# Alternating sparse attention with the gate products of a gated feed-forward layer

## The edit

The attention of two tiles (256 tokens) now alternates with the gate products of the two tiles before them: after each of the 12 gate steps of a group, each engine does one piece of the next group's attention. The dense layer runs in 6 groups of two tiles. The gate and value weights are loaded and split anew for each group (four raw buffers, three for the high parts); the low parts are made on GpSimd, in place of the raw ones. The output weights are loaded and split once and stay on chip; the products of a group are kept for all 12 slices (`ah`, `al`), and the output matmuls follow at the group's end. Keys are kept turned for both batches (`kT`), two heads per transpose, and GpSimd copies each tile's band of them to `kw`. The softmax weights are normalised before they are turned, and the attention output comes out of the matmul already turned, so that it is split from PSUM without a transpose. Key and value rows are loaded with 256 bytes per piece instead of 512. The router's products of a tile run inside the next group's output matmuls. Only the parts that differ most are shown.

```diff
+            def load_chunk(src, b, c, arrived):
+                chunk = src[b, :, c * CHT:(c + 1) * CHT, :].rearrange("h (p j) d -> j p h d", j=J)
+                for j in range(J):
+                    sp.dma_start(rows_in[:, c, j, :, :], chunk[j]).then_inc(arrived, 16)
...
+            def load_gates(p):
+                need(sp, gv_done, p - RAWS + 1)
+                cols = slice(p % FT * P, (p % FT + 1) * P)
+                for part, src in enumerate((w_gate, w_val)):
+                    sp.dma_start(graw[:, p % RAWS, part, :].rearrange("p (t n) -> p t n", t=KT),
+                                 src[:, cols].rearrange("(t p) n -> p t n", p=P)).then_inc(g_in[p % RAWS], 16)
...
+            def low_gates(p):
+                pool.wait_ge(gh_done, p + 1)
+                pool.tensor_tensor(gl[:, p % RAWS, :, :], graw[:, p % RAWS, :, :],
+                                   gh[:, p % HIGHS, :, :].bitcast(F32), ALU.subtract).then_inc(gl_done, 1)
...
             def values(t, g):
                 n = G * t + g
...
                 for h in range(HG):
-                    for a in range(A):
-                        qs = slice(a * HALF, (a + 1) * HALF)
-                        mm = pe.matmul(ps[qs, PV_B, h * VD:(h + 1) * VD], pT[:, g, h, qs],
-                                       vw[0:SC, A * (t % TPB) + a, HG * g + h, :], start=True, stop=True)
+                    for half in range(A):
+                        qs = slice(half * HALF, (half + 1) * HALF)
+                        at = h // 2 * P + half * HALF
+                        mm = pe.matmul(ps[h % 2 * D:(h % 2 + 1) * D, PV_B, at:at + HALF],
+                                       vw[0:SC, A * (t % CT) + half, HG * g + h, :], pT[:, g, h, qs],
+                                       start=True, stop=True)
                 mm.then_inc(pv_done, 1)
```

The order on TensorE, by gate step `i` of group `d`, and the groups:

```diff
+            def attend(d, i):
+                t = CT * d + 2
+                if i == 0:
+                    turn_q(t)
+                if i == 1:
+                    scores(t, 0)
+                if i == 2:
+                    turn_q(t + 1)
+                if i == 3:
+                    scores(t, 1)
+                if i == 4:
+                    turn_weights(t, 0)
+                if i == 5:
+                    values(t, 0)
+                    scores(t + 1, 0)
+                if i == 6:
+                    turn_weights(t, 1)
+                if i == 7:
+                    values(t, 1)
+                    scores(t + 1, 1)
+                if i == 8:
+                    turn_weights(t + 1, 0)
+                if i == 9:
+                    values(t + 1, 0)
+                if i == 10:
+                    turn_weights(t + 1, 1)
+                if i == 11:
+                    values(t + 1, 1)
...
+            for d in range(GROUPS):
+                for f in range(FT):
+                    gates(d, f)
+                    if d < GROUPS - 1:
+                        attend(d, f)
+                for i in range(3 * CT):
+                    project(d, i // 3, i % 3)
+                    if d == 0:
+                        turn_k(TPB + i)
                     else:
+                        route_before(d, i)
```

A gate step on ScalarE, the new `normalise` on VectorE, and the order on VectorE:

```diff
+            def gated(d, f):
+                p, use = FT * d + f, (FT + CT) * d + f
+                act.wait_ge(gv_done, p + 1)
+                act.activation(th[:, :], ps[:, use % GATE_BANKS, 0:CH], ACT.Tanh, scale=0.5).then_inc(tanh_done, 1)
+                if p + HIGHS < FT * GROUPS:
+                    high_gates(p + HIGHS)
+                act.wait_ge(a_done, p + 1)
+                act.activation(ah[:, f, :], a[:, :], ACT.Copy).then_inc(a_high, 1)
...
+            def normalise(t, g):
                 n = G * t + g
+                dve.wait_ge(exp_done, n + 1)
+                dve.tensor_reduce(den[:, :], sc[:, g, :, :], AX_X, ALU.add).then_inc(den_done, 1)
+                dve.wait_ge(den_done, n + 1)
+                dve.tensor_scalar(den1[:, :], den[:, :], 1e-9, None, ALU.add).then_inc(den_added, 1)
+                dve.wait_ge(den_added, n + 1)
+                dve.reciprocal(rden[:, :], den1[:, :]).then_inc(rden_done, 1)
+                dve.wait_ge(rden_done, n + 1)
+                dve.tensor_tensor(sc[:, g, :, :], sc[:, g, :, :], rden[:, :].unsqueeze(2).to_broadcast([P, HG, SC]),
+                                  ALU.mult).then_inc(p_ready, 1)
...
+            for d in range(GROUPS):
+                for f in range(FT):
+                    products(d, f)
+                    if d < GROUPS - 1:
+                        attend(d, f)
+                    low_products(d, f)
+                    if d < GROUPS - 1:
+                        attend_late(d, f)
...
```

More of the change, by code:

```diff
@@ L82, in sparse_attention_moe, with turns @@
     PIECES = WE // PIECE
[L83 to L87, removed]
-    assert HB == 2 and SLOTS % 2 == 1 and E % 2 == 0 and PIECES % STAGES == 0
[L94 to L121, removed]
+    STAGES = RAWS
+    assert D * 2 == P and DM == H * D == BANK and TPB == 6 and CHUNKS * QUAD <= P and J * CHUNKS == TPB
+    assert FT == 12 and KT * QUAD == P and 2 * E <= QUAD and PIECE == 2 * BANK and FT * GROUPS % RAWS == 0
+    assert HB == 2 and SLOTS % 2 == 1 and E % 2 == 0 and PIECES % STAGES == 0
+    TURN_NO = {}
+    def turns(*names):
+        for name in names:
+            TURN_NO[name] = len(TURN_NO)
+    turns(*(("k", n) for n in range(TPB)), ("q", 0), ("sum", 0), ("q", 1))
+    for d in range(GROUPS):
+        if d < GROUPS - 1:
+            turns(("q", CT * d + 2), ("q", CT * d + 3))
+        if d == 0:
+            turns(*(("k", TPB + n) for n in range(TPB)))
+        else:
+            turns(("x2", CT * d - 2), ("lg", CT * d - 2), ("x2", CT * d - 1), ("lg", CT * d - 1))
+        if d == 1:
+            turns(("sum", 1))
+    turns(("x2", NT - 2), ("lg", NT - 2), ("x2", NT - 1), ("lg", NT - 1))
     STEP_SH, STEP_OH, STEP_Z, STEP_SEL = 2, 6, 8, 34
@@ new lines, in sparse_attention_moe, with size_of, region, sb @@
+        ctx.enter_context(nc.sbuf_tensor("arena", [P, ARENA // 4], F32))
+        def size_of(shape, dt):
+            size = 2 if dt == BF16 else 4
+            for n in shape[1:]:
+                size *= n
+            return (size + 31) // 32 * 32
+        def region(at, limit):
+            end = [at]
+            def sb(name, shape, dt=F32):
+                lo = end[0]
+                end[0] = lo + size_of(shape, dt)
+                assert end[0] <= limit, (name, end[0], limit)
+                return nc.alloc_sbuf_tensor_at(name, shape, dt, offset=ARENA_AT + lo)
+            return sb, end
@@ new lines, in sparse_attention_moe @@
+        wol = wol("wol", [P, FT, DM], F32R)
+        ah = sb("ah", [P, FT, CH], F32R)
+        al = sb("al", [P, FT, CH], F32R)
+        GATES_AT = end[0]
+        xTh = sb("xTh", [P, 2, KT, CH], F32R)
+        xTl = sb("xTl", [P, 2, KT, CH], F32R)
+        gh = sb("gh", [P, HIGHS, 2, DM], F32R)
+        GATES_END = end[0]
+        th = sb("th", [P, CH])
+        u = sb("u", [P, CH])
+        a = sb("a", [P, CH])
+        x2 = sb("x2", [P, CT, DM])
+        x2T = sb("x2T", [P, KT, P])
+        parts = sb("parts", [P, P])
@@ L471, in load_piece @@
                 sp.dma_start(dst, src).then_inc(st_in[r], 16)
-            for m in range(STAGES):
-                load_piece(0, m, 0)
-            for b in range(B):
-                with sp.Fori(1 if b == 0 else 0, FT // 2) as j:
-                    for r in range(2):
-                        need(sp, w_split, 3 * (FT * b + 2 * j + r - 1))
-                        load_w(r, (2 * j + r) * P)
+            for c in range(CHUNKS):
+                load_k(0, c)
+            load_q(0)
+            sp.wait_ge(cleared, 1)
@@ L483, in _ @@
+            load_bands(0)
+            load_q(1)
+            for c in range(CHUNKS):
+                load_v(0, c)
+            load_bands(1)
+            load_gates(0)
+            load_gates(1)
+            load_q(2)
+            place_sums(0)
+            load_gates(2)
+            load_gates(3)
+            load_out(0)
+            load_q(3)
+            load_out(1)
+            load_bands(2)
+            load_out(2)
+            load_bands(3)
             for r, ap in enumerate((r_gate, r_scale)):
-                if r == 0:
-                    sp.wait_ge(wr_cleared, 1)
+                sp.wait_ge(wr_cleared, 1)
@@ L573, in _, with bands @@
-            pool.wait_ge(turn_emptied, TURNS)
+            def bands(t):
+                b, slot = t // TPB, t % CT
+                pool.wait_ge(ks_ready, CHUNKS * (b + 1))
+                need(pool, s_ready, G * (t - CT + 1))
+                for half in range(A):
+                    lo = t % TPB * P + half * HALF
+                    pool.tensor_copy(kw[:, slot, :, half, NBLK:SC], kT[:, b, :, lo:lo + BAND]).then_inc(kw_ready, 1)
+                for half in range(A):
+                    pool.tensor_copy(kw[:, slot, :, half, 0:NBLK], ksum[:, b, :, :]).then_inc(kw_ready, 1)
@@ L580, in _ @@
```

(200 more changed lines are left out.)

937 lines of the change are left out of this document (355 added, 582 removed).

## The program it belongs to

```python
# 1: attention over a band of |i - j| < 16 and over 24 block summaries (block = 32)
k_sum = k.reshape(B, H, nb, block, D).max(axis=3)
v_sum = v.reshape(B, H, nb, block, D).mean(axis=3)
scores_l = scale * np.matmul(q, k.transpose(0, 1, 3, 2))
mask_l = np.abs(pos[:, None] - pos[None, :]) < window
scores_s = scale * np.einsum('bhsd,bhnd->bhsn', q, k_sum) + np.log(block)
scores_all = np.concatenate([np.where(mask_l, scores_l, -1e9), scores_s], axis=-1)
a = np.exp(scores_all - np.max(scores_all, axis=-1, keepdims=True))
a = a / (np.sum(a, axis=-1, keepdims=True) + 1e-09)
x = np.matmul(a, np.concatenate([v, v_sum], axis=2))      # -> 1536 x 512
# 2: dense gated layer, 512 -> 1536 -> 512
g = x @ w_gate
x = (g * (1 / (1 + np.exp(-g))) * (x @ w_val)) @ w_out
# 3: each token goes to one of 8 experts (512 -> 1024 -> 512), scaled by two gates
e_idx = np.argmax(x @ w_router, axis=1)
out[mask_e] = gate_w * eom * (np.maximum(x[mask_e] @ w1[e], 0) @ w2[e])
```

## Where the time went without the edit

| | before |
|---|---|
| median of 3 runs | 644.6 us (635.23 to 645.79) |
| the profiled execution's own time | 635.27 us |
| its span in the profile | 633.4 us |
| TensorE matmul busy | 597.0 us (94%) |
| VectorE busy | 275.3 us (43%) |
| ScalarE busy | 234.1 us (37%) |
| GpSimd busy | 127.5 us (20%) |
| moved by DMA | 57.65 MB, 91 GB/s on average |

### One profiled run, no edit

The page is one execution under the profiler, slowest core; times in us unless marked ns, Lnnn a source line. Parts: engine busy times, 40 slices in busy tenths (PEclk is TensorE's granted clock), DMA queues, the critical chain, the costliest instruction groups (busy, mean ns, idle before and its releaser), DMA issues.

```text
span 633.4 us, 12052 instructions
## 1 busy us (share of the span) xinstructions
PE 597.0 (94%) x4317; PEld 513.3 (81%) x4318; DVE 275.3 (43%) x570; ACT 234.1 (37%) x514; POOL 127.5 (20%) x141
## 2 busy tenths in 40 slices
PE   8979869999999999999999999998599999999994
PEld 5656547899999999999999999986578888888883
DVE  1447758544444444464444444457774005600000
ACT  3446647433233333323323332335033443343441
POOL 3002225410000000000000000003335444555352
PEclk9999989999999999999999999997799999999998
DMA  9489773253111221113111314024265114210110
GB/s 236 79 156 218 145 156 82 73 162 99 51 50 50 82 67 50 50 52 100 51 50 52 97 50 151 0 99 134 73 227 199 50 34 149 67 50 33 50 37 32
DMA packets 82889, 57.65 MB, mean 91 GB/s; under 512 B 34407, under 2 KB 71271, under 8 KB 82856
## 3 DMA queue, kind: packets, MB, share of 16 engines
q1 hardware_dynamic: 80536, 49.87, 29.7%
q0 software_dynamic: 2320, 7.34, 3.6%
HBM read 49.71 MB, written 6.55 MB: 89 GB/s over the span
## 4 chain that ended last, share of the span: by engine, by line
PE 86%; DVE 5%; issue 3%; ACT 2%; DMA 2%; POOL 0%; ACTq 0%; DVEq 0%; POOLq 0%
PE ps L834 11%; PE ps L836 11%; PE ps L835 11%; PE ps L976 8%; PE ps L977 8%; PE ps L978 8%; PE ps L850 5%; PE ps L851 5%; PE ps L849 5%; PE ps L727 4%; PE ps L999 2%; PE ps L681 1%; PE ps L714 1%; DMA qraw<-in_q 1%; DVE sc L1309 1%
## 5 line engine op out<-in xcount | busy, mean ns | idle before, releaser
L834 PE MATMUL ps<-xTh,wh 128*128 128x256 f32 x576 | 163.1, 283 | 0.0
L835 PE MATMUL ps<-xTl,wh 128*128 128x256 f32 x576 | 163.0, 283 | 0.0
L836 PE MATMUL ps<-xTh,wl 128*128 128x256 f32 x576 | 163.0, 283 | 0.0
L834 PEld LDWEIGHTS ps<-xTh,wh 128*128 128x128 f32 x576 | 110.3, 191 | 3.2
L835 PEld LDWEIGHTS ps<-xTl,wh 128*128 128x128 f32 x576 | 110.3, 191 | 3.0
L836 PEld LDWEIGHTS ps<-xTh,wl 128*128 128x128 f32 x576 | 110.6, 192 | 0.0
L1384 DVE SCALAR_TENSOR_TENSOR u<-th,ps 128x256 f32<-128x256 f32 x72 | 30.3, 420 | 111.3 <-ACT th L1156 111.3
L1156 ACT ACTIVATE th<-ps 128x256 f32<-128x256 f32 x72 | 27.6, 383 | 135.9 <-PE ps L836 135.9
L607 POOL TENSOR_TENSOR ringl<-staged,ringh 128x1024 fp32r<-128x1024 f32 x3 | 7.1, 2355 | 309.5 <-ACT ringh L1204 309.4
L849 PE MATMUL ps<-wh,ah 128*128 128x512 f32 x144 | 56.7, 394 | 0.5 <-DVE al L1390 0.5
L851 PE MATMUL ps<-wh,al 128*128 128x512 f32 x144 | 57.0, 396 | 0.0
(11 more groups left out here) (182 smaller groups left out, 942.5 us busy)
## 6 DMA issues: line engine op xcount, KB each, us to landing
staged<-in_moe_w SPq DMA_DIRECT2D x24, 512.0 KB, 4.1
wraw<-in_moe_w_gate SPq DMA_DIRECT2D x24, 256.0 KB, 3.1
wraw<-in_moe_w_val SPq DMA_DIRECT2D x24, 256.0 KB, 3.4
wraw<-in_moe_w_out SPq DMA_DIRECT2D x24, 256.0 KB, 3.5
vw<-in_v SPq DMA_DIRECT2D x20, 192.0 KB, 5.3
kraw<-in_k SPq DMA_DIRECT2D x6, 512.0 KB, 5.1
qraw<-in_q SPq DMA_DIRECT2D x12, 256.0 KB, 6.0
vraw<-in_v SPq DMA_DIRECT2D x6, 512.0 KB, 6.7
```

Source lines behind the costliest of these rows:

```text
L834: pe.matmul(o, wh[:, r, part, col], xTh[:, t, tok], start=(t == 0), stop=False)
L835: pe.matmul(o, wh[:, r, part, col], xTl[:, t, tok], start=False, stop=False)
L836: mm = pe.matmul(o, wl[:, r, part, col], xTh[:, t, tok], start=False, stop=(t == KT - 1))
```

## Forecast, written ahead of the run

TensorE was taken to bound the kernel; 633 - 37 (gain) + 14 (first two tiles alone) + 12 (stalls) = 622 us profiled, about 10 us more for the median: 632 us, range 612 to 660 us.

## Measured

The kernel now needs 8.2% more time.

The changed kernel takes 691.85 us (median of 4 runs, 689.74 to 695.47) against 645.19 us for the kernel before (median of 4, 635.23 to 646.35). It is slower by about 47 us in the medians, and by a ratio of 1.082 with a 95% interval of 1.066 to 1.098. One thing is needed to read these numbers: the kernel before has two kinds of execution, near 635 and near 645 us; its median is of the longer kind, the ratio is taken with its executions of 635.23 and 644.6 us, and its profile (span 633.4 us) is of the shorter kind, so that the span of the changed kernel, 691.3 us, is longer by 57.9 us.

What follows compares the result with a forecast made beforehand.

Steps and rivals of the forecast that it cites:

- What bounds the kernel: Whole kernel: TensorE bounds it, busy 150.0 of 150 us in the dense part, 43.3 of 50 and 46.5 of 55 in attention.
- 15 us of idle time to win back: Attention part: interleaving with gate products can win back TensorE's idle time there, some 15 us.
- The work removed: Transposes: none of the attention output (6 us saved), half of each key transpose (8 us first, 8 us in second batch).
- The failed step: Gate steps: ScalarE waiting for weight transfers and VectorE behind GpSimd's low parts cost 12 us together, about 2 us per group.
- The strongest case against the forecast: Waits of VectorE and ScalarE: 0.6 us in each of 72 gate steps, 43 us, kernel 663 us; slower by over 2%: 0.20.
- a gain of 23 us: Whole kernel: 37 us gain less 14 us loss for the first two tiles, if nothing else stalls.
- 633 - 37 + 14 = 610 us: Profiled execution before, less the 37 us gain, plus 14 us for the first two tiles, without the 12 us of stalls.
- The weight transfers: Gate weights come six times instead of twice, queued with query loads; ScalarE waits in order; part of the 12 us.
- The gain of the interleaving: Attention alternating with gate products: about 37 us gain, from 15 us of TensorE idle time and removed transposes.
- 10 us for the median of before: Added to the 622 us for the profiled execution, since the median of before stands about 10 us above its profiled one.
- the 14 us for these two tiles: First two tiles: running alone at their latencies and waiting for value sums behind 256-byte transfers loses 14 us.

## Afterwards

### Why the prediction was wrong

The forecast was 632 us in a range of 612 to 660 us, most likely faster; the time is 691.85 us against 645.19 us before, slower by 47 us. For the profiled execution 622 us were forecast and 691.3 us measured, 69.3 us more. The main cause is contention between GpSimd and VectorE in SBUF: without it the kernel took 644.54 us, 47.3 us less.

**What bounds the kernel: right for before, but carried over to after too easily.** TensorE was taken to be the bound, with 15 us of idle time to win back in the attention part. With the change its idle time went from 36.4 to 94.7 us. The split of the weights, on GpSimd, now runs beside VectorE's work on the softmax weights, for which TensorE waits, in one program order per engine.

**The work removed: nearly right.** The forecast took off 22 us for transposes that fall away. The first query transpose starts at 12.05 instead of 19.42 us, 7.4 us earlier where 8 were estimated. In the variant without contention (zeros in place of the low parts of the gate weights) and with the softmax weights normalised earlier, TensorE is busy for 580.4 us, 16.6 us less than before. In the changed kernel itself nothing of it is seen (596.6 against 597.0 us): its mean granted clock is 0.940 against 0.981 before, and the same matmuls take longer.

**The failed step: 12 us for the waits on GpSimd and on the weight transfers together.** The mechanism was named, with a VectorE operation of before that took 2.34 us beside GpSimd's, but its price was 12 us in all. Measured, the contention alone costs 47 us: with GpSimd's subtraction replaced by a memset, and nothing else altered, the kernel took 644.54 us instead of 691.85 us, and its span fell by 50.7 us, from 691.3 to 640.6 us. This is the main cause, though not all of the loss: 640.6 us are still 7.2 us above the span of before. What happens is this: GpSimd subtracts 1024 elements per partition in 2.43 us, 72 times. VectorE's `al`, the subtraction that gives the low part of the gated products in each gate step, waits for the end of it (1.64 us instead of 0.42 us on average, and in 64 of 72 steps it ended 0.27 to 0.29 us behind GpSimd's). A few times the normalisation behind it waits for the next one (3 of 24 operations on four elements took 1.40 to 2.00 us instead of 0.17). TensorE waits up to 5.0 us for the normalised softmax weights, 46.1 us in 19 places between 53 and 405 us. The two meet in nearly every step and not at random: GpSimd's subtraction starts when ScalarE has made the high part of the gate weights, and ScalarE's next operation makes the high part `ah` for which `al` waits. That much could be read from the program; 72 x 1.22 us, as measured, are 88 us more on VectorE. The strongest case against the forecast had 0.6 us per step, 43 us, which is close to the 47 us of the contention; it ended at 663 us since it kept a gain of 23 us of which 3 us came.

**The rest of the miss, in spans.** Of the 69.3 us, 38.7 are contention beyond the 12 us (50.7 - 12). Another 10.8 us are the place of the normalisation in VectorE's order (from 640.6 to 629.8 us when the softmax weights are normalised at the start of the step, beside zeros for the low parts). The last 19.8 us are gain that did not come: with both hindrances gone 633 - 37 + 14 = 610 us were forecast and 629.8 us measured. The parts overlap, since the same change of order won 28 us while the contention was there.

That the length of one instruction counts was shown by cutting GpSimd's subtraction in eight: with more GpSimd time in sum (271.4 against 175.0 us) `al` fell to 0.508 us and the kernel took 652.38 us (one run). With the subtraction moved to VectorE, behind the weights in its order, `al` took 0.423 us and the kernel 652.69 us, although VectorE was busy for 331.2 us, nearly as long as in the changed kernel (344.7 us). The page "SBUF — State Buffer" of the Trainium skill states in its section "Who interferes with whom" that a VectorE instruction with two SBUF inputs contends with a GpSimd instruction that reads SBUF, not with one that only writes it. It calls the contention an exclusive lock. The traces agree: `al` ended at 300.22 us behind a subtraction that ended at 299.94 us, and took 0.423 us on average where GpSimd only filled with zeros. The section also names copies, casts and `tensor_scalar` in a two-port mode as operations that can contend, and a reduction as one that does not on trn2. The trace bears this out for `tensor_scalar` (2.00 us for four elements per partition beside a subtraction, 0.17 us alone) and for reductions (0.65 us in all 18 cases beside one); no run here shows it for copies and casts.

**The weight transfers: a small part of the term.** The transfers of the gate weights were forecast to delay ScalarE, and did so by 9.9 us in 16 places, but only one piece of 3.91 us of the chain that ended last, from 53 to 480 us, is theirs. With zeros in place of GpSimd's subtraction they come forward: ScalarE waits 21.2 us in 33 places, and 5.4% of the chain is theirs, though time on the chain is not time that would be saved. What they cost was not isolated by a run.

**The order as a term of its own: missing.** With the contention removed, 15.3 us of TensorE's waits for the softmax weights stay, and normalising them at the start of VectorE's step instead of its end then brought the time from 644.54 to 631.58 us (one run). With the contention present the same change of order brought it from 691.85 to 663.98 us. The forecast had no term for this: TensorE asks for the result of the normalisation only one gate step later.

**The gain of the interleaving: most of it did not come.** The variant without contention and with the better order took 631.58 us. That this is the forecast of 632 us is a coincidence, since the forecast holds 12 us of stalls that this variant does not have, and 10 us for the median of before; in like terms its span is 629.8 us where 610 us were forecast, and 3.6 us below the 633.4 us of before, with the low parts of the gate weights left out. TensorE's idle time, of which 15 us were to be won back, is 49.4 us in it against 36.4 us before. Where it lies can be read from the traces: behind the first 53 us the alternating part is nearly full (TensorE idle for 9.0 of 332 us, clock 0.99), but in the first 53 us, where the first two tiles run alone, it is idle for 19.3 us at a mean clock of 0.71, where the kernel before had 6.4 us and 1.00. So the 14 us for these two tiles look too small, but no run isolates them. In the changed kernel it is the same: 18.7 us idle at a clock of 0.73, and the first gate product at 49.42 us. A version that does the whole computation and gains was not run; the two that do it with less contention, the subtraction cut in eight and the subtraction on VectorE, took 652.38 and 652.69 us.

### What to carry to other kernels

Before an idle GpSimd is given work on SBUF, look at the VectorE operations that will run beside it: here a `tensor_tensor` and a `tensor_scalar` whose operands all lie in SBUF waited for the end of GpSimd's subtraction (1.64 us on average for 0.42 us of work), and everything behind them in VectorE's order waited too. If both are triggered by the same event, count a wait in every step; short GpSimd instructions cost more in sum and hurt less (271.4 instead of 175.0 us on GpSimd, and 39.5 us off the kernel). When pieces of a chain are spread over the steps of another loop, put the piece that another engine waits for at the front of the step, and count the distance in the in-order programs, not the free time of the engines.

### What was not expected of the hardware

- GpSimd's subtraction has a price per instruction that shows: eight pieces of 128 elements took 8 x 0.508 = 4.06 us on average (their summed busy time is 3.77 us per eight), one of 1024 took 2.43 us.
- An idle spot is paid twice. After one of 4.96 us TensorE had a granted clock of 0.50 (303.7 to 307 us), where it had 1.00 before (290 to 298 us). With the contention removed, TensorE's idle time fell by 41.1 us and the time for the same matmuls by 9.6 us more, with the granted clock from 53 to 405 us at 0.94 before the removal and at 0.99 from 53 to 390 us after it.
- A VectorE operation on four elements per partition took 2.00 us instead of 0.17, as long as the rest of the GpSimd instruction beside it.
